# Attention and two feed-forward layers on one core: block means of the first batch from dense value loads and one product a pair, two buffers of transposed probabilities, new order lists

**Profile.** One profiled execution on the slowest core, in us unless ns is written; L12 is line 12 of the kernel. 1 busy time (PEld: TensorE's weight loads), 2 busy tenths in 40 slices (PEclk: granted clock), 3 DMA queues, 4 the chain that ended last, 5 costly groups with the idle time before them and its releaser, 6 DMA issues.

```text
span 631.8 us, 10645 instructions
## 1 busy us (share of the span) xinstructions
PE 613.3 (97%) x3941; PEld 571.4 (90%) x3941; DVE 413.6 (65%) x953; ACT 309.0 (49%) x774; POOL 201.5 (32%) x224
## 2 busy tenths in 40 slices
PE   7588999999999999999999999999999999999998
PEld 7478999999999999999999989899989998999996
DVE  4445554566456544555555499878887888788775
ACT  4267544342232423232234477656765666556654
POOL 2839676000000000000133366334443444334431
PEclk9688999999999999999999999999999999999999
DMA  8978862022201221001433300001000000001001
GB/s 181 211 201 240 220 124 49 14 63 61 57 15 42 50 50 40 11 2 34 125 110 106 127 34 1 1 0 52 1 0 2 23 29 1 0 2 51 0 2 50
DMA packets 79187, 37.60 MB, mean 60 GB/s; under 512 B 56624, under 2 KB 73024, under 8 KB 78752
## 3 DMA queue, kind: packets, MB, share of 16 engines
q1 hardware_dynamic: 78880, 36.63, 22.8%
q0 software_dynamic: 256, 0.30, 0.2%
HBM read 32.58 MB, written 3.15 MB: 57 GB/s over the span
## 4 chain that ended last, share of the span: by engine, by line
PE 92%; DVE 2%; DMA 2%; SPq 1%; POOL 1%; ACT 1%; issue 0%; ACTq 0%; DVEq 0%; POOLq 0%
PE acc L876 15%; PE acc L878 14%; PE acc L877 14%; PE hid L876 11%; PE hid L878 10%; PE hid L877 10%; PE att L876 4%; PE att L878 4%; PE att L877 4%; PE att L866 2%; PE att L812 2%; PE att L845 1%; SPq L261 1%; PE att L852 1%; DMA vs_raw<-in_v_dram 1%; POOL vs_raw L429 1%
## 5 line engine op out<-in xcount | busy, mean ns | idle before, releaser
L876 PE MATMUL hid<-x_hi,w_in_hi 128*128 128x384 f32 x384 | 130.9, 341 | 2.6 <-DVE g_lo L725 1.8
L878 PE MATMUL hid<-x_hi,w_in_lo 128*128 128x384 f32 x384 | 129.8, 338 | 0.0
L877 PE MATMUL hid<-x_lo,w_in_hi 128*128 128x384 f32 x384 | 129.5, 337 | 0.0
L451 POOL TENSOR_TENSOR w_out_lo<-w_out_raw,w_out_hi 128x512 fp32r<-128x512 f32 x32 | 41.3, 1292 | 239.8 <-ACT w_out_hi L483 239.8
L876 PE MATMUL acc<-g_hi,w_out_hi 128*128 128x384 f32 x256 | 91.2, 356 | 0.0
L473 POOL TENSOR_SCALAR qpart<-habs,ab 128x384 f32<-128x384 f32 x64 | 44.0, 688 | 143.1 <-ACT poly L627 142.4
L878 PE MATMUL acc<-g_hi,w_out_lo 128*128 128x384 f32 x256 | 86.8, 339 | 0.0
L877 PE MATMUL acc<-g_lo,w_out_hi 128*128 128x384 f32 x256 | 86.5, 338 | 0.0
L483 ACT ACTIVATE g_hi<-hid 128x384 fp32r<-128x384 f32 x96 | 48.4, 504 | 71.1 <-PE acc L878 63.7
L725 DVE TENSOR_TENSOR g_lo<-hid,g_hi 128x384 fp32r<-128x384 f32 x64 | 35.6, 556 | 66.3 <-ACT g_hi L483 66.3
L876 PEld LDWEIGHTS hid<-x_hi,w_in_hi 128*128 128x128 f32 x384 | 72.5, 189 | 4.9 <-POOL w_in_lo L446 2.1
(11 more groups left out here) (145 smaller groups left out, 1159.6 us busy)
## 6 DMA issues: line engine op xcount, KB each, us to landing
w_in_raw<-in_moe_w_in_dram SPq DMA_DIRECT2D x32, 256.0 KB, 4.2
w_out_raw<-in_moe_w_out_dram SPq DMA_DIRECT2D x16, 512.0 KB, 4.2
vw<-in_v_dram SPq DMA_DIRECT2D x32, 120.0 KB, 5.3
q_raw<-in_q_dram SPq DMA_DIRECT2D x32, 96.0 KB, 2.6
vs_raw<-in_v_dram SPq DMA_DIRECT2D x4, 768.0 KB, 7.0
out_dram<-out_sb SPq DMA_DIRECT2D x12, 256.0 KB, 2.0
k_raw<-in_k_dram SPq DMA_DIRECT2D x16, 104.0 KB
k_raw<-in_k_dram SPq DMA_DIRECT2D x16, 100.0 KB
```

Of the source, the lines that this page charges most:

```text
L451: pool.tensor_tensor(w_out_lo[:, f, :], w_out_raw[:, f, :], w_out_hi[f][:, :].bitcast(F32), ALU.subtract).then_inc(pool_w_out, 1)
L876: pe.matmul(dst, lhs[0], rhs[0], start=start, stop=False)
L877: pe.matmul(dst, lhs[0], rhs[1], start=False, stop=False)
L878: return pe.matmul(dst, lhs[1], rhs[0], start=False, stop=stop)
```

**Timings so far.**

- median of 3 runs: 632.59 us
- profiled execution, device time: 633.66 us
- its span, first to last instruction: 631.8 us
- TensorE matmul busy: 613.3 us, 97%
- VectorE, ScalarE, GpSimd busy: 413.6, 309.0, 201.5 us
- mean granted TensorE clock: 0.984 of 2.4 GHz
- data moved by DMA: 37.60 MB

**Reference program.**

```python
# q, k, v: (2 batches, 8 heads, 768 tokens, 64)
k_sum = k.reshape(B, H, nb, 32, D).max(axis=3)       # one key per block of 32 tokens
v_sum = v.reshape(B, H, nb, 32, D).mean(axis=3)      # one value per block: the block mean
scores_l = scale * q @ k.T          # kept only where |i - j| < 16, else -1e9
scores_s = scale * q @ k_sum.T + log(32)
a = softmax(concat([scores_l, scores_s]))
attn = a @ concat([v, v_sum])       # -> x, (1536 tokens, 512)
h = x @ w_in1;  g = max(h, 0) + alpha * min(h, 0);              x = g @ w_out1
h = x @ w_in2;  g = (a0 + a1 h + a2 h^2 + a3 h^3) / (1 + |b0||h| + |b1| h^2 + 1e-6)
out = g @ w_out2                    # (1536, 512); w_in 512 x 2048, w_out 2048 x 512
```

**Change tried.** For batch 0, all tokens of a pair of heads are loaded densely: 96 partitions, each with 8 consecutive tokens of both heads (`v_all`, four DMAs of 384 KB). GpSimd adds these eight in three halvings. One product (new stage AV) with `avg`, a 96 x 120 matrix that holds 1/32 where a partition belongs to a block, gives the means on rows 96 to 119 of a PSUM bank, and ScalarE (new stage SU) spreads them to the six units of `vw0`. GpSimd keeps a copy in `vsum0` for chunk 1. The eight DMAs on GpSimd's queue are gone. `pt` has two buffers. RUN_UP and EARLY are gone; the hidden products of steps 0 and 1 are now stage HD at the end of FIRST_PE. Job 4's KQ leaves the lists and goes into step 0, its SC, NM, TR and PV into steps 2 and 3. GpSimd makes `w_in_lo` three steps ahead of `w_out_lo`. The first loads are issued in another order.

```diff
-    SOON = {(0, 1): [SC], (1, 1): [NM], (2, 1): [TR], (3, 0): [PV]}
+    SOON = {(0, 2): [KQ], (2, 0): [SC], (2, 2): [NM], (3, 0): [TR], (3, 2): [PV]}
...
-    RUN_UP = {(0, KQ): 8, (0, KX): 2, (1, KQ): 1, (0, SC): 2, (0, TR): 4, (2, TR): 3, (1, PV): 2, (3, TR): 2, (2, PV): 2}
-    EARLY = {(3, TR): [(0, (0, 1))], (2, PV): [(1, (0, 1))], (3, PV): [(0, (2,)), (1, (2,))]}
...
-    pt = place("pt", [P, UNITS, P])
+    pt = place("pt", [P, 2, UNITS, P])
...
+            def first_rest(p):
+                hs = heads(p)
+                sp.dma_start(v_all[p][0:RP, :, :], v[0, hs, :, :].rearrange("h (p t) d -> p h (t d)", t=RT)).then_inc(rest0_loaded[p], 16)
...  (load_values)
-                sp.wait_ge(pool_vs, vgroup(j) + 1)
+                if batch(j) == 0:
+                    sp.wait_ge(pool_v0, 1)
+                else:
+                    sp.wait_ge(pool_vs, vgroup(j) + 1)
...  (SyncE's order)
-            load_first_keys(0)
-            load_first_keys(1)
-            load_first_keys(2)
-            load_v_blocks(0)
-            load_first_keys(3)
-            load_v_blocks(1)
+            first_k(0)
+            first_q(0)
+            first_kx(0)
+            first_k(1)
+            first_q(1)
+            first_rest(0)
+            first_kx(1)
+            first_k(2)
+            first_q(2)
+            first_rest(1)
+            first_k(3)
+            first_kx(2)
+            first_q(3)
+            first_rest(2)
+            first_windows(0)
+            first_edges()
+            first_kx(3)
+            first_rest(3)
+            load_w_in(0, 0)
...  (GpSimd)
+            def add_tokens(p):
+                pool.wait_ge(rest0_loaded[p], 16)
+                for n in range(3):
+                    m = (RT * D) >> (n + 1)
+                    part = v_all[p][0:RP, :, :]
+                    pool.tensor_tensor(part[:, :, 0:m], part[:, :, 0:m], part[:, :, m:2 * m], ALU.add).then_inc(pool_sum, 1)
+                    pool.wait_ge(pool_sum, 3 * p + n + 1)
...
-            for g in range(2):
-                summarise_values(g)
-                spread_first_sums(g)
-            for f in range(WG):
-                split_w_in(f)
+            split_w_in(0)
+            split_w_in(1)
+            keep_first_sums()
+            split_w_in(2)
             for f in range(FT):
-                if f >= WG:
-                    split_w_in(f)
                 split_w_out(0, f)
+                if f + 3 < FT:
+                    split_w_in(f + 3)
...  (ScalarE)
-                        if j and h == 0:
-                            act.wait_ge(pe_v, j)
+                        if j >= 2 and h == 0:
+                            act.wait_ge(pe_v, j - 1)
+                elif stage == SU:
+                    act.wait_ge(pe_av, j + 1)
+                    copy(vw0[KW:KU, :, heads(p), :].rearrange("p u h d -> p u (h d)"),
+                         means_of(j)[KW:KU, :].unsqueeze(1).broadcast_to([NB, UNITS, P])).then_inc(act_su, 1)
...  (TensorE)
+                elif stage == AV:
+                    pe.wait_ge(pool_sum, 3 * (j + 1))
+                    if j == 1:
+                        pe.wait_ge(act_pt, 2)
+                    if j:
+                        pe.wait_ge(act_su, j)
+                    pe.matmul(means_of(j)[0:KU, :], avg[0:RP, :], v_all[p][0:RP, :, 0:D], start=True, stop=True).then_inc(pe_av, 1)
...  (PV of a first job)
-                        pe.wait_ge(sums0_loaded[p // 2], 16 * 4)
+                        pe.wait_ge(act_su, j + 1)
```

More of the change, by code:

```diff
@@ L46, in attention_two_mlps @@
     QTILES = CH // P
-    VG = 4
+    VG = 2
+    RT = 8
+    RP = S // RT
     STEPS = NCH * FT
@@ L99, in attention_two_mlps @@
     vw0 = place("vw0", [P, UNITS, H, D], offset=w_end - UNITS * H * D * 4)
-    vs_raw1 = place("vs_raw1", [P, BLOCK * D], offset=w_end - (UNITS * H + BLOCK) * D * 4)
+    v_all_late = place("v_all_late", [P, 4, RT * D], offset=w_end - (UNITS * H * D + 4 * RT * D) * 4)
     w_in_hi = [place(f"w_in_hi{f}", [P, KD, P], F32R) for f in range(FT)]
@@ L112, in attention_two_mlps @@
     x_lo = place("x_lo", [P, 2, KD, CH], F32R)
-    vs_raw0 = place("vs_raw0", [P, BLOCK * D], offset=top)
+    vs_raw = place("vs_raw", [P, BLOCK * D], offset=top)
+    v_all_early = place("v_all_early", [P, 4, RT * D], offset=top)
+    v_all = [t[:, 2 * n:2 * n + 2, :] for t in (v_all_early, v_all_late) for n in range(2)]
     y_raw = place("y_raw", [P, 2, KD, CH])
@@ L119, in attention_two_mlps @@
     ident = place("ident", [P, P])
-    vs_raw = [vs_raw1 if g == 1 else vs_raw0 for g in range(VG)]
     shared = top
@@ L137, in attention_two_mlps @@
     g_neg = place("g_neg", [P, CH])
+    avg = place("avg", [P, KU], offset=top - CH * 4)
     g1_hi = place("g1_hi", [P, R1, CH], F32R)
@@ L173, in attention_two_mlps @@
         edges0_loaded = sem("edges0_loaded")
-        sums0_loaded = [sem(f"sums0_loaded{n}") for n in range(2)]
+        rest0_loaded = [sem(f"rest0_loaded{p}") for p in range(NPAIR)]
         k_loaded, kx_loaded, q_loaded = sem("k_loaded"), sem("kx_loaded"), sem("q_loaded")
@@ L222, in sums_of, with means_of @@
             return bk[h][:, UP * P:UP * P + UP]
+        def means_of(j):
+            return (acc[3] if j == 0 else att[1])[:, 0:P]
         def kx_jobs(j):
@@ L243, in vgroup @@
         def vgroup(j):
-            return batch(j) * 2 + pair(j) // 2
+            return pair(j) // 2
         def banks(j):
@@ L316, in load_values @@
                 sp.dma_start(vw[outside, s, t, :, :], v[b, h0:h0 + 2, 0:WINDOW, :].rearrange("h p d -> p h d")).then_inc(v_loaded[s], 16)
-                sp.wait_ge(pool_vs, vgroup(j) + 1)
+                if batch(j) == 0:
+                    sp.wait_ge(pool_v0, 1)
+                else:
+                    sp.wait_ge(pool_vs, vgroup(j) + 1)
                 for h in range(2):
                     r = (pair(j) % 2) * 2 * NB + h * NB
-                    src = vsum[r:r + NB, vgroup(j), :].unsqueeze(1).broadcast_to([NB, UNITS, D])
+                    rows = vsum0[:, pair(j), h, :] if batch(j) == 0 else vsum[r:r + NB, vgroup(j), :]
+                    src = rows.unsqueeze(1).broadcast_to([NB, UNITS, D])
                     sp.dma_start(vw[KW:KU, s, :, h, :], src).then_inc(v_loaded[s], 16)
             def load_v_blocks(g):
[L324 to L327, removed]
+                if g == 0:
+                    sp.wait_ge(pe_av, NPAIR)
+                else:
+                    sp.wait_ge(pool_vs, g)
+                sp.dma_start(vs_raw[0:4 * NB, :],
+                             v[1, 4 * g:4 * g + 4].rearrange("h (n j) d -> (h n) (j d)", j=BLOCK)).then_inc(vs_loaded[g], 16)
             def load_w_in(m, n):
@@ L345, in load_w @@
                 load_w_out(m, n)
-            load_first_keys(0)
-            load_first_keys(1)
-            load_first_keys(2)
-            load_v_blocks(0)
-            load_first_keys(3)
-            load_v_blocks(1)
-            sp.dma_start(alpha_rows[0:FT, :], alpha.rearrange("(f p) -> f p", p=P)).then_inc(alpha_loaded, 16)
[L354 to L359, removed]
+            first_k(0)
[17 more added lines that the diff above has]
+            load_w_in(0, 0)
+            first_windows(1)
+            sp.dma_start(alpha_rows[0:FT, :], alpha.rearrange("(f p) -> f p", p=P)).then_inc(alpha_loaded, 16)
+            first_windows(2)
+            first_windows(3)
+            load_w_out(0, 0)
+            load_w_in(0, 1)
             load_keys(4)
-            load_w_out(0, 0)
-            load_w(0, 1)
+            load_w_out(0, 1)
             load_w(0, 2)
@@ L418, in _ @@
             pool.wait_ge(pool_ready, 4)
+            own = avg[0:RP, KW:KU]
+            pool.memset(avg[:, :], 0.0).then_inc(pool_avg, 1)
+            pool.wait_ge(pool_avg, 1)
+            pool.memset(own, 1.0 / BLOCK).then_inc(pool_avg, 1)
+            pool.wait_ge(pool_avg, 2)
+            pool.affine_select(out=own, in_=own, compare_op=ALU.is_ge, fill=0.0, base=0,
+                               pattern=[[-BLOCK // RT, NB]], channel_multiplier=1).then_inc(pool_avg, 1)
+            pool.wait_ge(pool_avg, 3)
+            pool.affine_select(out=own, in_=own, compare_op=ALU.is_ge, fill=0.0, base=BLOCK // RT - 1,
+                               pattern=[[BLOCK // RT, NB]], channel_multiplier=-1).then_inc(pool_avg, 1)
+            pool.wait_ge(pool_avg, 4)
+            def add_tokens(p):
[5 more added lines that the diff above has]
+                    pool.wait_ge(pool_sum, 3 * p + n + 1)
+            for p in range(NPAIR):
+                add_tokens(p)
             tree = 0
@@ L427, in summarise_values @@
                 while n >= D:
-                    rows = vs_raw[g][0:4 * NB]
+                    rows = vs_raw[0:4 * NB]
                     pool.tensor_tensor(rows[:, 0:n], rows[:, 0:n], rows[:, n:2 * n], ALU.add).then_inc(pool_tree, 1)
@@ L432, in summarise_values, with keep_first_sums @@
                     n //= 2
```

(25 more changed lines are left out.)

39 lines of the change are left out of this document (23 added, 16 removed).

**Estimate beforehand.** TensorE, busy 97%, was taken as the bound, its losses before step 4. Step 2 at 41.0 plus 15.5 put step 4 at 56.5 against 62.70, 6.2 us earlier: 626.4 us in runs, range 621.0 to 633.0.

**Effect.**

| | before | changed |
|---|---|---|
| median | 633.04 us (4 runs, 632.51 to 634.97) | 625.79 us (4 runs, 624.19 to 627.81) |
| profiled execution, its span | 633.66, 631.8 | 627.17, 625.5 |
| mean granted clock of it | 0.984 | 0.995 |

A forecast was written before the change was run, and what follows sets the result against it.

The forecast's parts named there:

- fixed point: Step 4 of the first layer on TensorE, same work done in both kernels: forecast 56.5 against 62.70, 6.2 us earlier.
- The old chain: PV of job 0 at 29.32 waits for means by GpSimd's DMA, behind additions and a load; the change removes it.
- What is late next: Start of the kernel: loads until 17 to 18 us, then ScalarE's in-order list, last `x_hi` done at 35.2.
- term one: When step 2 begins (before: 50.94): 39.1 without clock cost, taken as 41.0 with it.
- Rival D: Means come late all the same, from loads sharing DMA engines with windows: costs 0 to 3 us, 629; chance 0.14.
- upper bound of 47.0: Step 2's beginning if TensorE's clock stays low throughout the attention.
- The second buffer of `pt`: ScalarE's list: it lets TR run ahead of PV; alone it is worth nothing.
- Term two: Step 2 to step 4: 15.5 us (before 11.76), with 3.0 idle ahead of job 4's PV and 1.7 for the clock.
- signs of being wrong: Step 2 after 45, loads still running when ScalarE asks for weights, or new TensorE waits later than 65 us.
- Rival A: No change: clock stays low in the whole attention, step 2 at 47.0, step 4 at 62.5, time 632.4; chance 0.17.
- B: Slower: weight chain behind job 4, low clock, step 5 waits a second time, 3 us; time 637.1; chance 0.10.
- C: Better: clock up from 21 us and stays, wait of 1.5; step 4 at 51.4, time 621.3; chance 0.12.

The follow-up runs named there:

- e5: Kernel before, with the block means of batch 0's first jobs left out (zeros instead, GpSimd's eight DMAs gone): 630.03 us, ratio 0.9937.
- e2: Changed kernel with step 6's weight rounding moved from step 2 to step 3 on ScalarE, loads as they were: 621.66 us, 0.9800 of the kernel before.
- a0_again: The changed kernel run again without edits, as base for the follow-up runs: 627.16 us, 0.9897 of the kernel before.
- e4: Changed kernel with 22 run-up products put back: 628.20 us, 0.9902 of the kernel before.
- e7: Changed kernel with the edits of e1 and e2 together: 622.03 us, 0.9819 of the kernel before.
- e8: e2's kernel with the 22 run-up products in addition: 622.91 us, 0.9823 of the kernel before.
- e1: Changed kernel with SyncE issuing the weights of steps 6 and 7 ahead of job 5's keys and job 4's values: 622.12 us, 0.9813 of the kernel before.
- e6: Changed kernel with two memsets (about 3.7 us) on GpSimd ahead of the last pair's additions: 629.94 us, 0.9945 of the kernel before.
- e3: Changed kernel with one buffer of transposed probabilities (`pt`), as before: 630.41 us, 0.9938 of the kernel before.
- e10: Kernel before, with its 26 run-up products left out: 635.30 us, ratio 1.0004.

**Why the prediction was right.**

The time, the sign and the places were right. That the total is so close is in part luck: the fixed point came 1.1 us earlier than forecast (55.42, not 56.5), and 0.9 us of slow clock fell behind it, where the prediction charged nothing.

- **The fixed point.** From step 4 to the end the kernel before takes 569.1 us and the changed one 570.1, so the gain could be read from one place in TensorE's list.
- **The old chain** (PV at 29.32 waits for the means): shown by e5, 3.8 us.
- **What is late next: loads to 17 us, then ScalarE's list.** KX of job 2 waits for its keys until 16.83; SU takes 0.80 (0.85 charged), the additions 2.6 a pair (2.4). The list was laid out to end at 35.2: in e2, whose clock column shows no fall behind 17 us, the last `x_hi` ends at 35.27, in the changed kernel at 36.18. The price of "no room" for the weights shows too: in a0_again, e2, e4, e7 and e8 ScalarE waits for the first of them (0.15 to 2.17 us), until 27.7 to 28.4; in e1 they came at 26.5, and its step 2 began 0.9 us ahead of e2's.
- **The clock in term one** (1.9 us charged, 0 to 7.9 as bounds): mis-sized. Step 2 was put at 39.1 without any charge and at 41.0 with it. It begins at 40.21, and in e2 at 39.70. The 0.6 us of e2 over 39.1 lie in small pieces behind ScalarE's list; the 0.5 between the two profiles are the most that can be put down to the half clock at 27 us. Rival D was near as well: the last dense values land at 25.3, not 24, and the product that needs them waits 0.2 to 1.3 us in five of the profiles (a0_again, e1, e2, e7, e8), though not in the changed kernel's own. e6 shows that path to be tight. How much of the rest is D's and how much the weights' was not separated.
- **The rule of the clock.** The Trainium skill says that the slow clock is the default and activity lifts it ("TensorE: Matmul & The Clock Gate", Part 1, What's actually happening). e4 and e8 agree: behind products nobody reads SC of job 0 takes 0.85 us, without them 1.48. That such products therefore pay, and the upper bound of 47.0, was the prediction's own step, and no pair of runs shows it: loads, GpSimd and ScalarE set the pace.
- **The second buffer of `pt`, "alone worth nothing".** Not tried alone in the kernel before. Inside the new lists it is worth 2.6 us (e3): I gave it no term, though its gain is part of the schedule that I laid out.
- **Term two** (15.5 us from step 2 to step 4): 15.2, from other parts. TensorE's work up to the wait took 10.5 us (9.9 counted), the wait 3.2 (3.0), PV at the low clock 1.5 (0.9 at the full one). Of the 1.7 charged for the clock 0.6 is that PV and 0.9 fell behind step 4's beginning. e1 and e2 show the cause of the wait from both ends, the load and the list.

Two slips of the prediction changed nothing here. Half of D's chance is 0.07, not 0.12, so the parts named for "faster" give 0.63, not the 0.68 behind its 0.71. And one of its signs of being wrong, loads still running when ScalarE asks for weights, contradicts its own forecast of the wait behind `w_out_raw`; it came at 49.64 and 52.02, just as term two had it.

Rival A (step 2 at 47.0) did not come, and B needed step 2 later than 46. C asked for a clock that stays up and half the wait; the changed kernel had neither. e2, which removes the wait altogether, comes out at C's time (621.7 against 621.3), but it is another list.

**What to carry to other kernels.**

Where one engine executes a list in order and another waits for it, look for the instruction in that list that depends on a late load: moving it behind what the other engine needs gave as much here as moving the load. Measure products that keep the clock up against none: here they raised the clock and gained nothing, because the engine that they sped up then waited for others. A second buffer was worth 2.6 us here inside an order that lets ScalarE run ahead; look at the two together.

**What the runs showed of the hardware.**

The clock column is 1.00 from 4 to 17 us in the changed kernel, but SC of job 0 in that window takes 1.48 us, as at 27.14 in a window of 0.66, where the full clock gives 0.85. a0_again, e2 and e10 show the same (1.00 in the column, 1.48 for SC of job 0), and e2's mean granted clock is given as 1.000. In these profiles a column of 1.00 at the start does not tell the level; the duration of a known group does.

SC of job 3 runs at half clock in the changed kernel (27.14, behind an idle of 1.78 us) and at the full one in its repeat a0_again (25.86, 0.85 us, behind an idle of 1.55), where the low clock comes later (0.60 from 30 to 35 us). The same program thus shows the low clock in different places, and a single profile is a poor measure of a change that works through the clock.
